# Paced early loads, another order in the lead-in and at the tail, and the last r product made by ScalarE

## The edit

Five things change. The first chunk's V is loaded in its wide form only (one part now in the place of ku) and its state product reads it from there, so the plain load of V for chunk 0 goes. The loads of the lead-in wait for one another, and those of w and of V for chunk 1 are issued earlier. In the lead-in the transposes of k, the state product, the Silu table load, the weight splits and the tree of chunk 1 change places. For chunks 1 to 5 the last level's product on r, formerly made by VectorE in place and copied by ScalarE, is made by ScalarE as the scale of its copy, in ten instructions per batch. At the end, the down-projection of the third-last step is put behind the last up-projections.

```diff
@@ -62,9 +62,9 @@
 RAW_SLOTS = 6
 SLOTS = 3 * NJ
 
-STEADY = dict(diag=(9, None), r_flat=(13, 13), k_token=15, kt_copy=(15, 16), attend=18, evict=(18, 19),
+STEADY = dict(diag=(9, None), r_flat=(11, 13), k_token=15, kt_copy=(15, 16), attend=18, evict=(18, 19),
               sums=(19, 21), s_update=22, mean=22, inverse=23, newton=25, norm=27, split=28, bonus=33)
-FIRST = dict(diag=(9, None), r_flat=(None, None), k_token=17, kt_copy=(19, 19), attend=16, evict=(17, 18),
+FIRST = dict(diag=(9, None), r_flat=(None, None), k_token=19, kt_copy=(21, 21), state=22, attend=16, evict=(17, 18),
              sums=(None, None), s_update=29, mean=18, inverse=20, newton=22, norm=24, split=25, bonus=29)
 LATER = 1
 SECOND_DIAG = 11
@@ -104,10 +104,11 @@
 
 ORDER2 = sorted(range(NSTEPS), key=free_step)
 
-EARLY_HI = {0: (0, 1, 2, 3), 14: (4,), 15: (5,), 21: (6,), 30: (7, 8)}
-EARLY_LO = {13: (0, 1, 2, 3, 4, 5)}
-FIRST_HI = {0: (9, 10), 1: (11,), 2: (12,), 5: (13,), 6: (14,), 7: (15,), 8: (16,), 9: (17,)}
-FIRST_LO = {0: (6, 7), **{j: (j + 7,) for j in range(1, NSTEPS - 7)}}
+EARLY_HI = {0: (0, 1, 2, 3), 17: (4,), 19: (5,)}
+EARLY_LO = {13: (0, 1, 2, 3), 28: (4,)}
+FIRST_HI = {0: (6, 7), 1: (8, 9), 2: (10,), 5: (11, 12), 6: (13,), 7: (14, 15), 8: (16,), 9: (17,)}
+FIRST_LO = {0: (5,), 1: (6,), 2: (7,), 3: (8,), 4: (9, 10), 5: (11,), 6: (12, 13), 7: (14,), 8: (15,), 9: (16,),
+            10: (17,)}
 
 
 def h_slots():
@@ -141,6 +142,15 @@
         odd = [i for i in range(T) if i // L % 2]
         cols.append(s % T // L == t[:, odd] // L - 1)
     return np.concatenate(cols, 1).astype(np.float32)
+
+
+def downs_at(i):
+
+    if i == NSTEP - 2:
+        return []
+    if i == NSTEP - 1:
+        return [i - 2, i - 1]
+    return [i - 1] if i else []
 
 
 def place_of(n, k):
@@ -211,7 +221,7 @@
         raw1 = x2[:, :, :].rearrange("p k t -> p (k t)").rearrange("p (z a f) -> p z a f", a=2, f=DM)
         raw2 = arena.rearrange("p (z a f) -> p z a f", a=2, f=DM)
         v_wide = [place[name][:, 0:B * DM].rearrange("p (c k h f) -> p c k h f", c=B, k=KD, h=2)
-                  for name in ("flat", "xr")]
+                  for name in ("flat", "ku")]
 
         g_ps = psum("g_ps", [P, 512])
         v_ps = psum("v_ps", [P, 512])
@@ -381,14 +391,15 @@
 
         @block.sync
         def _(sp):
-            def load_wr(q):
+            def load_w(q):
+
                 if q:
-
                     sp.wait_ge(r_upd, r_update_n(q - 1, 0, B - 1))
                     sp.wait_ge(k_upd, update_n(q - 1, 0, B - 1))
-                    sp.wait_ge(tree_done, NL * q)
-                if q:
-                    sp.dma_start(ww, w_t[q]).then_inc(w_in, 16)
+                    sp.wait_ge(tree_done, NL * (q - 1) + 1)
+                sp.dma_start(ww, w_t[q]).then_inc(w_in, 16)
+
+            def load_r(q):
                 if q > 1:
                     sp.wait_ge(r_flat_done, chunk_n(q - 2, B - 1))
                 elif q:
@@ -398,15 +409,13 @@
                         sp.wait_ge(zeroed, 1)
                     sp.dma_start(rr[HALF[half], half], r_t[q, half * D:(half + 1) * D])\
                       .then_inc(r_in, 16)
-                if q == 0:
-                    sp.dma_start(ww, w_t[q]).then_inc(w_in, 16)
 
             def load_k(q):
                 sp.wait_ge(kt_done, chunk_n(q - 1, B - 1))
                 sp.dma_start(kk, k_t[q]).then_inc(k_in, 16)
 
             def load_v(q):
-                if q:
+                if q > 1:
                     sp.wait_ge(y_done, chunk_n(q - 1, B - 1))
                     sp.wait_ge(u_done, chunk_n(q - 1, B - 1))
                 sp.dma_start(vv, v_s[q]).then_inc(v_in, 16)
@@ -428,29 +437,35 @@
                 sp.dma_start(raw1[:, s % RAW_SLOTS], wts1[s // 3, :, s % 3].rearrange("p (a f) -> p a f", a=2))\
                   .then_inc(raw1_in[s], 16)
 
-            load_wr(0)
+            load_r(0)
+            load_w(0)
             sp.wait_ge(k_in, 16)
             sp.wait_ge(w_in, 16)
             for s in range(RAW_SLOTS - 2):
                 raw_load(s)
             sp.dma_start(gcol[:], g_col).then_inc(g_in, 16)
-            sp.wait_ge(lev_done, level_n(0, NM - 1, B - 1))
-            for part in range(2):
-                sp.dma_start(v_wide[part], v_first[:, part]).then_inc(v_first_in[part], 16)
-            for s in range(RAW_SLOTS - 2, RAW_SLOTS):
-                raw_load(s)
-            load_v(0)
-            load_wr(1)
+            sp.wait_ge(raw1_in[RAW_SLOTS - 3], 16)
+            load_w(1)
+            sp.dma_start(v_wide[0], v_first[:, 0]).then_inc(v_first_in[0], 16)
+            sp.wait_ge(w_in, 32)
+            sp.wait_ge(lev_done, level_n(0, 0, B - 1))
+            sp.dma_start(v_wide[1], v_first[:, 1]).then_inc(v_first_in[1], 16)
+            sp.wait_ge(v_first_in[0], 16)
+            raw_load(RAW_SLOTS - 2)
+            sp.wait_ge(v_first_in[1], 16)
+            raw_load(RAW_SLOTS - 1)
+            sp.wait_ge(raw1_in[RAW_SLOTS - 2], 16)
+            load_v(1)
+            load_r(1)
             for s in range(RAW_SLOTS, RAW_SLOTS + 3):
                 raw_load(s)
             load_k(1)
-            raw_load(RAW_SLOTS + 3)
-            load_v(1)
-            for s in range(RAW_SLOTS + 4, NSTEPS):
+            for s in range(RAW_SLOTS + 3, NSTEPS):
                 raw_load(s)
             for q in range(1, NQ):
                 if q + 1 < NQ:
-                    load_wr(q + 1)
+                    load_w(q + 1)
+                    load_r(q + 1)
                     load_k(q + 1)
                 repack(q)
                 if q + 1 < NQ:
@@ -487,8 +502,10 @@
                 L = LEVELS[n]
                 if n:
                     pool.wait_ge(tree_done, q * NL + n)
-                if q and L == LEVELS[-1]:
+                if q > 1 and L == LEVELS[-1]:
                     pool.wait_ge(s_upd, chunk_n(q - 1, B - 1))
+                if q > 1 and 2 * L == LEVELS[-1]:
+                    pool.wait_ge(r_flat_done, chunk_n(q - 2, B - 1))
                 double_products(nc.gpsimd, L).then_inc(tree_done, 1)
 
             def build_tree(q):
@@ -513,12 +530,14 @@
                     tree_step(0, li)
                 for c in range(B):
                     update_k(0, li, c)
-            pool.wait_ge(k_upd, update_n(0, NL - 1, B - 1))
-            pool.wait_ge(y_done, B)
+            build_tree(1)
+            pool.wait_ge(tree_done, 2 * NL)
+            pool.wait_ge(u_done, B)
             nc.gpsimd.memset(place["flat"][ROWB // 2:ROWB], 0.0).then_inc(pool_set, 1)
             pool.wait_ge(pool_set, 4)
             for q in range(1, NQ):
-                build_tree(q)
+                if q > 1:
+                    build_tree(q)
                 for li in range(NL):
                     for c in range(B):
                         if q < NQ - 1 or li < NL - 1:
@@ -588,14 +607,7 @@
                         last = nc.scalar.activation(amat[s:s + T, c, :, s:s + T], diag[s:s + T, c], ACT.Copy)
                     last.then_inc(diag_copied, 1)
                 for c in batches_at(q, k, "r_flat"):
-
-                    act.wait_ge(r_upd, r_update_n(q, NL - 1, c))
-                    if q == 1:
-                        act.wait_ge(pool_set, 4)
-                    g = slice(c * PAIRS, (c + 1) * PAIRS)
-                    for half, rows in enumerate(HALF):
-                        last = nc.scalar.activation(r_flat[rows, g, :], rr[rows, half, g, :], ACT.Copy)
-                    last.then_inc(r_flat_done, 1)
+                    scaled_r(q, c)
                 for c in batches_at(q, k, "kt_copy"):
                     if q < NQ - 1:
                         act.wait_ge(kt_done, chunk_n(q, c))
@@ -607,15 +619,32 @@
                     if q:
                         evict(q, c)
                     square(q, c)
+                if q == 0 and k == plan(q)["state"]:
+                    nc.scalar.activation(hid[:, 0, 0:1], ones[:, 0:1], ACT.Silu)
                 if k == plan(q)["bonus"] and q < NQ - 1:
                     bonus_k(q + 1)
                 if k == plan(q)["inverse"]:
                     act.wait_ge(ms_read, q + 1)
                     nc.scalar.activation(square_sum, inv, ACT.Abs_reciprocal_sqrt).then_inc(root_done, 1)
-                    if q == 0:
-                        nc.scalar.activation(hid[:, 0, 0:1], ones[:, 0:1], ACT.Silu)
                 if k in range(plan(q)["split"], plan(q)["split"] + KD):
                     split_x_hi(q, k - plan(q)["split"])
+
+            def scaled_r(q, c):
+
+                act.wait_ge(r_upd, r_update_n(q, NL - 2, c))
+                act.wait_ge(tree_done, q * NL + NL - 1)
+                if q == 1:
+                    act.wait_ge(pool_set, 4)
+                else:
+                    act.wait_ge(y_done, chunk_n(q - 1, c))
+                L = LEVELS[-1]
+                for half, rows in enumerate(HALF):
+                    g = slice(c * PAIRS, (c + 1) * PAIRS)
```

(35 more changed lines are left out.)

## The computation

```python
def _attn_ref(r, k, v, w, u):                       # B, H, S, D = 2, 8, 768, 48
    state = zeros(B, H, D, D)
    for t in range(S):
        cur = einsum('bhd,bhe->bhde', u[None] * k[:, :, t], v[:, :, t])
        y[:, :, t] = einsum('bhd,bhde->bhe', r[:, :, t], state + cur)
        state = w[:, :, t, :, None] * state + einsum('bhd,bhe->bhde', k[:, :, t], v[:, :, t])
    return y

def _moe_ref(x, w_gate, w_val, w_out, rms_g):       # x 1536 x 384, hidden 1536
    xn = x / sqrt(mean(x * x, -1) + 1e-06) * rms_g
    g = xn @ w_gate
    return (g * sigmoid(g) * (xn @ w_val)) @ w_out

def _moe2_ref(x, w_a, w_b, w_out):
    return ((x @ w_a) * (x @ w_b)) @ w_out

y = _moe2_ref(_moe_ref(tokens_by_features(_attn_ref(...)), ...), ...)
```

## Baseline

| what | value |
|---|---|
| median of 3 runs | 578.63 us (578.13 to 578.92) |
| profiled execution, time / span | 579.63 us / 577.8 us |
| PE busy | 553.9 us (96%) |
| PEld busy | 487.6 us (84%) |
| DVE busy | 299.7 us (52%) |
| ACT busy | 234.7 us (41%) |
| POOL busy | 101.1 us (17%) |
| mean granted TensorE clock | 0.994 |
| chain of waits | PE 78%, DVE 11%, issue 4%, ACT 4%, DMA 2% |

### One profiled run, no edit

How to read it: one execution, slowest core, us unless ns; L and a number is a source line. 1 busy time by engine, 2 the same in 40 slices (tenths; PEclk the granted TensorE clock), 3 DMA queues, 4 the chain that set the end, 5 groups by cost and what they waited for, 6 DMA issues and landing times.

```text
span 577.8 us, 13917 instructions
## 1 busy us (share of the span) xinstructions
PE 553.9 (96%) x5966; PEld 487.6 (84%) x5966; DVE 299.7 (52%) x557; ACT 234.7 (41%) x509; POOL 101.1 (17%) x132
## 2 busy tenths in 40 slices
PE   8877999999999999999999999999999999999997
PEld 7766898898989888988899998888888888888885
DVE  6959867965693769367735677321232212312211
ACT  2663656175336535543653566212232221322122
POOL 6824330540153025103400000000000000000000
PEclk9989999999999999999999999999999999999999
DMA  7592350121002110210004700000001000010001
GB/s 204 178 249 82 92 120 3 36 47 49 7 31 60 36 34 3 61 35 4 2 8 193 299 2 1 0 1 0 1 0 56 1 1 0 2 54 1 0 1 54
DMA packets 10765, 29.03 MB, mean 50 GB/s; under 512 B 1776, under 2 KB 4688, under 8 KB 9936
## 3 DMA queue, kind: packets, MB, share of 16 engines
q1 hardware_dynamic: 10304, 27.57, 15.5%
q10 hardware_dynamic: 400, 0.58, 0.4%
HBM read 25.29 MB, written 2.36 MB: 48 GB/s over the span
## 4 chain that ended last, share of the span: by engine, by line
PE 78%; DVE 11%; issue 4%; ACT 4%; DMA 2%; POOL 0%; DVEq 0%; ACTq 0%; POOLq 0%
PE g_ps L1077 8%; PE v_ps L1077 8%; PE g_ps L1078 7%; PE g_ps L1079 7%; PE v_ps L1079 7%; PE v_ps L1078 7%; PE o_ps L1083 7%; PE o_ps L1077 4%; PE o_ps L1079 4%; PE o_ps L1078 4%; PE o_ps L1084 3%; PE a_ps L958 2%; DVE arena L742 2%; DMA arena<-k_t 2%; DVE diag L762 2%
## 5 line engine op out<-in xcount | busy, mean ns | idle before, releaser
L896 DVE TENSOR_TENSOR hid<-v_ps,hid 128x256 f32<-128x256 f32 (+1 forms) x108 | 55.4, 513 | 200.6 <-PE v_ps L1079 175.1
L696 ACT ACTIVATE h_both<-hid 128x256 fp32r<-128x256 f32 (+1 forms) x108 | 52.8, 488 | 171.8 <-DVE hid L896 171.5
L1077 PE MATMUL g_ps<-x_hi,w_hi 128*128 128x256 f32 (+1 forms) x324 | 105.4, 325 | 5.3 <-DVE x_lo L860 2.9
L1077 PE MATMUL v_ps<-x_hi,w_hi 128*128 128x256 f32 (+1 forms) x324 | 105.5, 326 | 0.0
L1078 PE MATMUL g_ps<-x_lo,w_hi 128*128 128x256 f32 (+1 forms) x324 | 103.4, 319 | 0.0
L1079 PE MATMUL g_ps<-x_hi,w_lo 128*128 128x256 f32 (+1 forms) x324 | 103.4, 319 | 0.0
L1078 PE MATMUL v_ps<-x_lo,w_hi 128*128 128x256 f32 (+1 forms) x324 | 103.3, 319 | 0.0
L1079 PE MATMUL v_ps<-x_hi,w_lo 128*128 128x256 f32 (+1 forms) x324 | 103.3, 319 | 0.0
L680 ACT ACTIVATE hid<-g_ps 128x256 f32<-128x256 f32 (+1 forms) x108 | 49.0, 454 | 126.3 <-PE g_ps L1079 125.9
L508 POOL TENSOR_TENSOR arena<-arena 112x256 f32<-112x256 f32 x82 | 76.0, 939 | 111.0 <-PE a_ps L958 93.9
L906 DVE TENSOR_TENSOR h_both<-hid,h_both 128x256 fp32r<-128x256 f32 (+1 forms) x108 | 59.9, 555 | 45.1 <-ACT h_both L696 44.8
(11 more groups left out here) (97 smaller groups left out, 687.5 us busy)
## 6 DMA issues: line engine op xcount, KB each, us to landing
x<-wts SPq DMA_DIRECT2D x18, 384.0 KB, 5.2
arena<-wts SPq DMA_DIRECT2D x6, 1152.0 KB, 11.9
arena<-w_t SPq DMA_DIRECT2D x6, 448.0 KB, 4.5
arena<-r_t SPq DMA_DIRECT2D x12, 192.0 KB, 3.7
arena<-v_s SPq DMA_DIRECT2D x6, 384.0 KB, 3.2
arena<-k_t SPq DMA_DIRECT2D x5, 448.0 KB, 5.4
out<-x SPq DMA_DIRECT2D x4, 384.0 KB, 3.4
arena<-v_first SPq DMA_DIRECT2D x2, 384.0 KB, 3.4
```

The source lines that it names most:

```text
L696: nc.scalar.activation(h_part(i, h_hi), hid[:, i % 2, 0:width(n)], ACT.Copy)\
L896: nc.vector.tensor_tensor(both, v_ps[:, 0:width(n)], both, ALU.mult).then_inc(hid_done, 1)
L1077: nc.tensor.matmul(o, w_hi[w][:, f], hi, start=start, stop=False)
```

## Timing with the edit

The edit cost 0.9% of the run time.

The kernel after took 584.55 us in the median of 4 runs (584.39 to 585.12), the kernel before in the same comparison 578.77 us (578.13 to 578.98): a ratio of 1.009, 95% interval 1.0062 to 1.0118. It became 5.8 us slower. The profiled execution took 584.62 us, its span is 582.8 us.

The account below looks back on a forecast made before the run. TensorE, busy 96% of the span, was taken to bound the kernel. Terms of -2.0 - 1.8 - 1.5 - 0.1 + 0.8 = -4.6 us gave 574.0 us, 8 times in 10 between 570.5 and 577.8.

Parts of the forecast that it names:

- ScalarE's small copies add about 0.8 us.: Chunk steps where ScalarE already copies the diagonal and wide levels: twenty small copies per chunk replace four, adding about 0.8 us.
- the strongest way to the other side: Scaled copies delay the gate copy over 1 us in each of five chunks, lead-in stays as it is: 580.5 us.
- The first up-projection starts 1.5 to 2.5 us earlier.: Lead-in: two of VectorE's six low parts of x leave the way to the norm; counted as -2.0 us.
- The clock holds and gives 1.8 us.: End of lead-in: with TensorE's wait gone, seventeen 256-column products no longer run at about twice their time; -1.8 us.
- The load of k comes sooner, 1.5 us.: Lead-in: next chunk's load of k, whose bonus held ScalarE to 41.6 us, has fewer loads ahead; -1.5 us.
- The tail gives 0.1 us.: End of the kernel: the swapped order gives about 0.1 us, since only a short wait stands there.

## Afterwards

### Why the prediction was wrong

The forecast was 574.0 us with a range of 570.5 to 577.8; measured were 584.55 us, where 578.77 was before. **The main cause is the last level's r product on ScalarE.** Its ten small copies take 2.77 us of ScalarE per batch where the two plain copies took 1.28, so 3.0 us more per chunk, in two steps in which ScalarE was already busy 85% of the time. The gate copies behind it (ScalarE's reads of the gate's products out of g_ps) come late, TensorE has to wait before it can write g_ps again, and in the trace 8.5 us are lost over five chunks. The rest of the change did gain, less than was forecast. With that product put back on VectorE and all else of the change kept the kernel took 575.88 us (0.9933 of before); with that product alone moved to ScalarE in the old kernel, 587.71 us (1.0156); with the new waits and places kept but two wide copies in place of the ten small ones (the product left out), 575.84 us. The kernel before took 580.42 us beside these three.

Point by point:

- *"ScalarE's small copies add about 0.8 us."* This is the step that failed: the term came to 8.5 us. The mechanism was right, and it was even half of what was named as the strongest way to the other side, a delay of over 1 us in each of five chunks beside a lead-in that gains nothing, 580.5 us; the delay was 1.3 to 2.4 us, and the time passed 580.5 although the lead-in did gain. The term was sized by TensorE's wait for gate copies before the change (2.1 us after 100 us), which says how long it waited then and not how much room ScalarE had left. The room was to be read by step. Steps run here from one product of gate and value on VectorE to the next; worked out from the two traces for chunk 1 of the first layer:

```
          before: step us, ScalarE busy     after: step us, ScalarE busy
step 3    5.96  5.04                        6.79  6.60
step 4    3.77  3.25                        4.74  4.63
step 5    7.59  2.79                        7.10  2.78
```

  Before, ScalarE had 0.9 and 0.5 us free in steps 3 and 4. The change adds 3.0 us to the two together (their busy time grows by 1.6 and 1.4): an estimate from the rows before and that price is 3.0 - 1.4 = 1.6 us lost per chunk, 8 us in five, close to the 8.5 us that the traces show. Step 5, where ScalarE had 4.8 us free, gave back only 0.5 us.

- *What a small copy costs.* The 48x64 scaled copy takes 331 ns and the 48x256 copy 412 ns, where one 48x512 copy took 627 ns (means of the profile); an eighth of the columns costs half the time, so cutting this copy into pieces was dear. The Trainium skill, page ScalarE: Activation LUTs, section What ACT_TABLE_LOAD costs, gives 186 ns + 0.833 ns per column, about 93 ns more for each pointer operand, and an overlap of about 93 ns between neighbours; an estimate from these figures for the three shapes, the scale of the first counted as a pointer, is 332, 399 and 613 ns, and the trace agrees within 4%.

- *"The first up-projection starts 1.5 to 2.5 us earlier."* It started 1.3 us later, at 37.94 us. The four low parts that were left took 1309 ns each instead of 998, beside the tree products of chunk 1, which GpSimd now made from 26.93 to 32.83 us; the contention was moved from the Newton step (1.27 to 0.42 us) to the low parts. In the three other traces with the tree in this place they took 1389 to 1390 ns, in the one with the old lead-in 998. That the tree's place is the cause is argued from their standing side by side, and was not tried by itself. The state product waited 2.2 us for ScalarE's copy of k, and the sixteen products that only keep TensorE busy ran behind it from 35.31 to 38.18 us, in front of the up-projection, whose first low part of x was ready at 36.1. In the six traces the first up-projection starts at 36.6 and 35.6 us with the old lead-in, and at 37.9, 37.5, 37.2 and 36.1 us with the new one; the best of the new ones lies between the two old ones, so no gain is shown here.

- *"The clock holds and gives 1.8 us."* The size was about right, by luck: the first seventeen up-projection products took 2.0 us from start to start (37.94 to 39.93) instead of 3.7 (36.63 to 40.30). But the clock did not hold. TensorE's wait was moved and not removed, 2.21 us in front of the state product instead of 2.88 in front of the up-projection; the granted clock fell behind it (0.87 from 30 to 35 us, 0.79 from 35 to 40) and was back at 1.00 when the up-projection began. In the kernel with the r product back on VectorE, which has the same lead-in, it stayed at 1.00 over these 10 us; there the state product took 0.93 us and the sixteen products 2.05, here 1.52 and 2.87. An estimate from these rows: the fall cost 1.4 us ahead of the up-projection, nearly all of the 1.7 us gained in it.

- *"The load of k comes sooner, 1.5 us."* ScalarE's first gate copy started at 39.54 instead of 42.97 us, and that sets the 3.0 us by which the lead-in hands over. Of these 3.4 us 2.0 are the earlier start of the bonus of k (37.93 instead of 39.89), and the other 1.5 come from something that the forecast did not count: two weight splits (1.56 us) that stood between the bonus and the gate copy now stand behind it. The gain from the load itself is not shown: in the kernel with the old lead-in and only the r product moved the bonus started at 38.03 us, in the four traces with the new lead-in at 37.1 to 37.9. In the same way the four traces with the new lead-in hand over 3.0 to 4.2 us earlier than the trace of before, but the one with the old lead-in did so 2.1 us earlier, too. The times say it better: with all but the r product kept the kernel was 3.9 us faster (2.7 to 5.2, from the ratio's interval), lead-in and tail together, where the forecast had 5.4 us for them.

- *"The tail gives 0.1 us."* The traces show 0.5 us (the lag falls from 5.45 us to 4.97 at the end), and 0.5 us as well in the three other kernels that had the new tail, and none in the one without it.

### What to carry to other kernels

Before work goes from one engine to another, read the receiving engine's busy time in the very steps that receive it, not its share of the span: ScalarE was busy 41% of the span and 85% of the two steps that mattered. A scale that differed by group of columns made ten instructions of two here, 2.77 us instead of 1.28, so price the pieces and not the columns. Ask what the relief of the giving engine is worth: in the trace of before none of TensorE's waits after 100 us ended with VectorE's r product, and without it the kernel took 575.84 us, with it 575.88. And read the times of a lead-in from more than one trace: two with the same old lead-in differed by 2.1 us.

### What the runs showed that was not expected

How the same ScalarE work is spread weighs as much as its amount. With both batches' copies in one step instead of two neighbouring ones the kernel took 593.34 instead of 584.55 us (kernels before beside them 580.42 and 578.77), and the trace lost 18.5 us behind the lead-in instead of 8.5. TensorE's longest wait for a gate copy grew from 0.7 to 1.8 us in chunks 1 to 3, from 1.4 to 2.8 in chunk 0 and from 1.3 to 2.6 in chunk 4. More than half of the loss on top is the clock. Behind four of these five waits the granted clock of 5 us fell to 0.66 to 0.70, that is, in part of them it was 1.2 GHz instead of 2.4; behind the wait of 1.83 us in chunk 1 it stayed at 1.00. The step that follows lasted 7.11 us in chunk 1, and 8.68 and 8.67 us in chunks 2 and 3 after waits of 1.84 and 1.83 us. So a fall cost about 1.6 us; an estimate from these three steps is about 6 of the 10 us for all four.
